# The third tile of each round searched by its folded half-rows, folded two rounds ahead on VectorE

## The diff under test

Tile 2 is folded like the others, by VectorE itself: `fold_rest(r)` takes the maximum and the minimum of the two half-rows, the first half read from PSUM (`s_ps`), the second from the copy in SBUF. It runs at the end of VectorE's round r - 2, after `kth`. The search then treats all three tiles alike, 288 wide. TensorE's tile 0 waits for the fold of the tile 2 before it, which still reads `s_ps`. For rounds 0 and 1 the folds stand at the start and within round 0.

```diff
@@ -65,7 +65,7 @@
 LATE_SUMS = 2
 DIFFERENCES = (1, 1, 0, 0, 1, 1, 2, 2)
 TOP_BUFS = 3
-CHAIN_STEPS = CHAIN * GROUP + SMALL_CHAIN * FOLDED
+CHAIN_STEPS = (CHAIN + SMALL_CHAIN) * GROUP
 
 TOKENS = BATCH * SEQ
 D = HEADS * HEAD
...
@@ -505,7 +505,8 @@
             fall = hb("fall", [P, FOLDED, HALF])
             upper = hb("upper", [P, FOLD_BUFS, FOLDED, HALF])
             lower = hb("lower", [P, FOLD_BUFS, FOLDED, HALF])
-            work = hb("work", [P, SEQ])
+            rest_upper = hb("rest_upper", [P, AHEAD, HALF])
+            rest_lower = hb("rest_lower", [P, AHEAD, HALF])
             top = hb("top", [P, TOP_BUFS, GROUP, TOP_STEP * TOPK])
             smaller = hb("smaller", [P, GROUP, TOPK // 2 + 1])
             kth = hb("kth", [P, TOP_BUFS, GROUP])
...
@@ -1160,6 +1161,14 @@
                 dve.wait_ge(sum_step, r + 1)
                 nc.vector.reciprocal(inverse[:, r % 2, :], full_sum[:, r % 2, :]).then_inc(inverses_ready, 1)
 
+            def fold_rest(r):
+
+
+                wait_apart(dve, passed, scores_copied, scored(r, FOLDED))
+                for part, larger in ((rest_upper, ALU.max), (rest_lower, ALU.min)):
+                    nc.vector.tensor_tensor(part[:, r % AHEAD, :], s_ps[:, 0, 0:HALF],
+                                            scores[:, r % RING, FOLDED, HALF:SEQ], larger).then_inc(rest_step, 1)
+
             def one_round(r):
                 slot, steps = r % FOLD_BUFS, [r * CHAIN_STEPS]
 
...
@@ -1174,34 +1183,29 @@
                     steps[0] += 1
                     return steps[0]
 
-                def full(k, before):
-                    if k == 0:
-
-                        wait_apart(dve, passed, scores_copied, scored(r, FOLDED))
-                    return select(k, scores[:, r % RING, FOLDED, :] if k < 2 else work[:, :], work[:, :],
-                                  best_eight(r, FOLDED, k // 2), before)
-
-                upper_at, lower_at, full_at = [0] * FOLDED, [0] * FOLDED, 0
-                if r == 0:
-                    for k in range(CHAIN):
-                        full_at = full(k, full_at)
-                for k in range(CHAIN):
-                    if k < 2:
-
-                        wait_apart(dve, passed, fold_step, r * 3 + (1 if k == 0 else 3))
-                    for i in range(FOLDED):
-                        part = upper[:, slot, i, :]
+                orders = ((FOLDED,), range(FOLDED)) if r == 0 else (range(GROUP),)
+                upper_at, lower_at = [0] * GROUP, [0] * GROUP
+                for order, k in itertools.product(orders, range(CHAIN)):
+                    for i in order:
+                        if k < 2 and i == 0:
+
+                            wait_apart(dve, passed, fold_step, r * 3 + (1 if k == 0 else 3))
+                        if k == 0 and i == FOLDED:
+                            wait_apart(dve, passed, rest_step, r * 2 + 1)
+                        part = upper[:, slot, i, :] if i < FOLDED else rest_upper[:, r % AHEAD, :]
                         upper_at[i] = select(k, part, part, best_eight(r, i, k // 2), upper_at[i])
                         if k == INVERSE_AT + 1 and i == 0 and r > LATE_SUMS:
                             inverses(r - 1)
-                    if r > 0:
-                        full_at = full(k, full_at)
-                    if k == 0:
-
-                        wait_apart(dve, passed, fold_step, r * 3 + 2)
-                    for i in range(FOLDED if k < SMALL_CHAIN else 0):
-                        part = lower[:, slot, i, :]
+                    for i in order if k < SMALL_CHAIN else ():
+                        if k == 0 and i == 0:
+
+                            wait_apart(dve, passed, fold_step, r * 3 + 2)
+                        if k == 0 and i == FOLDED:
+                            wait_apart(dve, passed, rest_step, r * 2 + 2)
+                        part = lower[:, slot, i, :] if i < FOLDED else rest_lower[:, r % AHEAD, :]
                         lower_at[i] = select(k, part, part, best_eight_lower(r, i, k // 2), lower_at[i])
+                    if r == 0 and k == SMALL_CHAIN and 0 in order:
+                        fold_rest(1)
                     if k == INVERSE_AT and r > LATE_SUMS:
                         full_sums(r - 1)
 
...
@@ -1211,12 +1215,15 @@
                                         AX.X, ALU.min).then_inc(pair_step, 1)
                 dve.wait_ge(pair_step, r + 1)
                 nc.vector.tensor_reduce(kth[:, r % TOP_BUFS, :], smaller[:, :, :], AX.X, ALU.max).then_inc(kth_ready, 1)
+                if in_range(r + AHEAD):
+                    fold_rest(r + AHEAD)
                 if 1 <= r <= LATE_SUMS:
                     full_sums(r - 1)
                     inverses(r - 1)
 
-            dve.wait_ge(top_pads_ready, 2)
+            dve.wait_ge(top_pads_ready, 1)
             dve.wait_ge(sum_pads_ready, 1)
+            fold_rest(0)
             for r in range(ROUNDS):
                 one_round(r)
 
...
@@ -1371,6 +1378,9 @@
                     if (r, i) != (0, 2):
 
                         wait_apart(pe, passed, scores_copied, other)
+                    if i == 0 and r != 1:
+
+                        wait_apart(pe, passed, rest_step, max(r, 1) * 2)
                 if i < 2:
 
                     keys = k_sb[:, slot, HALF:SEQ] if i == 0 else k_diff[:, r % PPB, :]
...
@@ -1534,6 +1544,7 @@
                 if r == COUNT_AT:
 
                     pe.wait_ge(scores_copied, ROUNDS * GROUP)
+                    wait_apart(pe, passed, rest_step, ROUNDS * 2)
                     count_tokens(nc, pe, shared, early_part, early, s_ps[:, 0, :])
             for item in round_items(RECTIFY_LAST) + round_items(TURN_LAST):
                 moe_group(*item[1:])
```

More of the change, by code:

```diff
@@ L575, in program @@
         rest_pads_ready = sem("rest_pads_ready")
+        rest_step = sem("rest_step")
         pair_step = sem("pair_step")
@@ L754, in _ @@
             nc.gpsimd.memset(top[:, :, :, 1:2], HUGE).then_inc(top_pads_ready, 1)
-            nc.gpsimd.memset(top[:, :, FOLDED:GROUP, 3:TOPK + 2:TOP_STEP], -HUGE).then_inc(top_pads_ready, 1)
             nc.gpsimd.memset(sums[:, :, :, 1:2], EPS).then_inc(sum_pads_ready, 1)
```

## What the kernel has to compute

```python
def _attn_ref(q, k, v):                 # q, k, v: (4, 8, 576, 64)
    scores = scale * np.matmul(q, k.transpose(0, 1, 3, 2))
    kth = np.partition(scores, -32, axis=-1)[..., -32:-31]
    mask = scores >= kth
    scores = np.where(mask, scores, -1000000000.0)
    scores = scores - np.max(scores, axis=-1, keepdims=True)
    attn = np.exp(scores)
    attn = attn / (np.sum(attn, axis=-1, keepdims=True) + 1e-09)
    return np.matmul(attn, v)

x = attn_out as 2304 rows of 512
x = np.maximum(np.maximum(x @ w1, x @ w2), x @ w3) @ w_out          # w: 512 x 768, w_out: 768 x 512
logits = x @ w_gate + modality_bias[modality_id]                    # 8 experts
out[i] = gate[i] * (np.maximum(x[i] @ w1[e], 0) @ w2[e])            # e = argmax of the logits, w: 512 x 1024 x 512
```

## Where the time went without the edit

| | |
|---|---|
| time | 941.1 us, median of 3 (940.96 to 941.2) |
| profiled execution | 940.93 us, its span 939.3 us |
| chain that ended last, by engine | PE 82%, issue 6%, DVE 5%, ACT 4%, POOL 3% |

### One profiled run, no edit

The page is one execution under the profiler, slowest core; times in us unless marked ns, Lnnn a source line. Parts: engine busy times, 40 slices in busy tenths (PEclk is TensorE's granted clock), DMA queues, the critical chain, the costliest instruction groups (busy, mean ns, idle before and its releaser), DMA issues.

```text
span 939.3 us, 17673 instructions
## 1 busy us (share of the span) xinstructions
PE 893.5 (95%) x5132; PEld 690.4 (74%) x5133; DVE 719.3 (77%) x2191; ACT 566.0 (60%) x1274; POOL 618.3 (66%) x592
## 2 busy tenths in 40 slices
PE   5698989999999999999999999999999999999997
PEld 2354958668685777759686786858686898998996
DVE  6999999999999999999999999999803721251211
ACT  3776778678777787778786787766532321332221
POOL 7989888877877798868888778774552421231221
PEclk9799999999999999999999999999999999999999
DMA  8612112321212212121211221111052161116110
GB/s 268 209 46 60 48 47 68 97 83 46 70 47 58 67 49 69 44 72 57 58 57 46 82 59 56 48 37 37 16 157 93 46 225 42 48 36 233 45 56 33
DMA packets 69270, 70.84 MB, mean 75 GB/s; under 512 B 15456, under 2 KB 50560, under 8 KB 69184
## 3 DMA queue, kind: packets, MB, share of 16 engines
q1 hardware_dynamic: 65264, 59.44, 20.9%
q0 software_dynamic: 3920, 10.40, 3.5%
HBM read 59.05 MB, written 10.76 MB: 74 GB/s over the span
## 4 chain that ended last, share of the span: by engine, by line
PE 82%; issue 6%; DVE 5%; ACT 4%; POOL 3%; DMA 0%; SPq 0%; DVEq 0%; POOLq 0%; ACTq 0%
PE m_ps L1443 19%; PE m_ps L1525 11%; PE m_ps L1469 9%; PE o_ps L1416 8%; PE s_ps L1508 8%; PE t_ps L1400 6%; PE m_ps L1457 6%; PE s_ps L1383 4%; PE o_ps L1508 3%; PE s_ps L1378 3%; DVE top L1171 2%; PE t_ps L1378 2%; PE m_ps L1476 2%; PE m_ps L1462 1%; PE t_ps L1497 1%
## 5 line engine op out<-in xcount | busy, mean ns | idle before, releaser
L823 POOL TENSOR_TENSOR scores<-scores,below 128x576 f32<-128x576 f32 x144 | 182.6, 1283 | 90.0 <-ACT below L961 89.6
L1443 PE MATMUL m_ps<-xT,w_sb 128*128 128x192 f32 x1152 | 200.6, 328 | 1.6 <-ACT xT L1003 1.6
L1443 PEld LDWEIGHTS m_ps<-xT,w_sb 128*128 128x128 f32 x1152 | 185.5, 190 | 5.6 <-issue 3.6
L1171 DVE MAX8 top<-upper 128x8 f32<-128x288 f32 x384 | 159.3, 448 | 0.3 <-issue 0.3
L996 ACT COPY probsT<-t_ps 128x384 f32<-128x384 f32 x240 | 106.6, 492 | 38.3 <-PE t_ps L1400 38.3
L1173 DVE MATCH_REPLACE8 upper<-top,upper 128x288 f32<-128x288 f32 x288 | 125.4, 443 | 0.2 <-issue 0.2
L831 POOL TENSOR_SCALAR probs<-probs,inverse 128x576 f32<-128x576 f32 x144 | 105.1, 748 | 30.9 <-DVE inverse L1161 30.7
L1400 PEld LDWEIGHTS t_ps<-ident,probs 128*128 128x128 f32 x720 | 86.1, 141 | 44.8 <-issue 20.7
L1400 PE MATMUL t_ps<-ident,probs 128*128 128x128 f32 x720 | 103.6, 275 | 13.0 <-ACT probsT L996 11.8
L969 ACT ACTIVATE probs<-scores,shift 128x576 f32<-128x576 f32 x144 | 111.9, 784 | 2.3 <-POOL scores L823 1.8
L961 ACT ACTIVATE below<-scores,steep_kth 128x576 bf16<-128x576 f32 x144 | 109.4, 777 | 2.2
(11 more groups left out here) (208 smaller groups left out, 1749.9 us busy)
## 6 DMA issues: line engine op xcount, KB each, us to landing
k_sb<-keys_t SPq DMA_DIRECT2D x48, 288.0 KB, 2.6
v_sb<-values SPq DMA_DIRECT2D x48, 256.0 KB, 2.7
raw<-e_w SPq DMA_DIRECT2D x12, 1024.0 KB, 5.3
maxout_rows<-x_rows SPq DMA_DIRECT2D x18, 256.0 KB, 2.2
q_sb<-queries_t SPq DMA_DIRECT2D x48, 64.0 KB, 2.5
w_sb<-w SPq DMA_DIRECT2D x2, 1536.0 KB, 8.5
q_rest<-queries_t SPq DMA_DIRECT2D x96, 16.0 KB, 2.3
v_sb<-values SPq DMA_DIRECT2D x48, 32.0 KB, 2.6
```

Of the source, the lines that this page charges most:

```text
L823: nc.gpsimd.tensor_tensor(scores[:, r % RING, i, :], scores[:, r % RING, i, :], below[:, i, :], ALU.subtract).then_inc(masked_ready, 1)
L1171: nc.vector.max(best, src).then_inc(topk_step, 1)
L1443: ins = nc.tensor.matmul(dst[:, a * BLK:(a + 1) * BLK], w_sb[:, w, c, (first + a) * P:(first + a + 1) * P], xT[:, m % 2, c, b % SPAN * BLK ...
```

## Timing with the edit

New time over old: 1.016, so slower.

The changed kernel takes 955.91 us (median of 6 runs, 954.88 to 957.6) against 941.05 us for the kernel before: 14.9 us slower, ratio 1.016 (95% interval 1.0147 to 1.0173). Lines of the file moved: tile 0's scores are now L1388, the fold is L1169, `kth` L1217.

The account below looks back on a forecast made before the run. TensorE was taken to set the pace, about 13.65 us a round against 13.35 for VectorE alone. Five stalls of TensorE, 8 us together, on the kernel before's 941.05 us led to a forecast of 948.5 us, range 942.5 to 953.

Parts of the forecast that it names:

- the steady wait: TensorE's first score tile, after its two short rounds, waits for VectorE's two new passes: 1.8 us less about 0.2.
- VectorE's gain: VectorE's round: seven wide passes removed (4.8 us), ten narrow (3.9) and two half-row passes (0.8) added, about 0.1 us left.
- 5 x 1.6 = 8 us: TensorE stalls at about 130, 241 to 251, 360, 470 and 579 us, 8 us in all, nothing giving it back.
- The other side that was named: VectorE's round shortened by 0.3 us, its lead covering TensorE's wait: 937 us; chance 0.12 of faster by over 0.2%.

## Looking back

### Why the prediction was wrong

The change folds the third score tile on VectorE, with one half read from PSUM, and so TensorE may not overwrite that PSUM tile before VectorE has done the fold at the end of its round. The main cause of the loss is this new wait of TensorE on VectorE. Put alone into the kernel before, as one semaphore wait on `kth` and with no work added, it took the time from 941.1 to 949.5 us. With the folds read from SBUF and no wait the changed kernel took 946.1 us, against 955.9 with wait and PSUM read; and with the first three rounds left as before, 943.5 without the wait and 954.6 with it. So the wait costs 8.4 us by itself, and these two pairs of kernels differ by 9.8 and 11.1 us, out of 14.9. In both pairs the kernel without the wait reads SBUF, where the fold passes took up to 1.67 us beside GpSimd and not 0.46, so the wait with its fold passes may cost more than the pairs show. No run has the PSUM read without the wait, as TensorE could then overwrite the scores before they are read. The PSUM read itself is not the cost: with the wait kept and both halves read from SBUF the kernel took 978.8 us.

- **Direction and mechanism of the steady wait: right.** The prediction said that VectorE saves little, that it isn't the limit, and that TensorE, whose rounds are uneven, would stand at the first score tile of a round behind its two short rounds. In the changed kernel's trace it stands there for 1.42 us each time; the place that the prediction worked from (251.33 us in the kernel before) is at 260.13 us. TensorE's start slips by 1.5 us each time; 1.6 had been predicted.
- **VectorE's gain: undersized, and without effect.** Predicted 0.1 us a round, measured 0.22 (13.13 against 13.35 us). With the wait gone, and VectorE's rounds 13.28 us apart as the folds then read SBUF, nothing came of it: TensorE took 109.2 us for eight rounds with the new search as with the old.
- **The step that failed was the sum of the stalls, "5 x 1.6 = 8 us".** The prediction counted five stalls of TensorE, of 1.6 us each, and nothing else (added to 941.1 us they give 949.1; it put down 948.5). Three terms were missing or too small, by the traces of the profiled executions, whose spans differ by 16.7 us.
  - *The first 160 us were mis-sized.* They were put down as one stall of 1.6 us at about 130. There VectorE set the pace (its thresholds, `kth`, came 13.35 us apart), and TensorE ran ahead of it: it began round 6 at 86.69 us while VectorE ended the round before at 90.22, and round 9 at 127.83 with VectorE's end at 130.28. The wait takes that head start away. By its round 11 TensorE was 7.3 us late; with the old search in the first three rounds, but the wait kept, 4.4 us (161.37 against 156.96); with the wait alone in the kernel before, 3.3 us (160.23).
  - *The folds at the start were not counted.* VectorE must fold round 1's tile inside round 0 and round 2's right behind it, and the latter's scores come late because TensorE waits for the former. VectorE waited 2.52 us and started its round 1 at 27.98 us instead of 23.02. Leaving the first three rounds as before gained 2.9 us in the profiled execution, 1.3 in the medians; without any wait of TensorE on VectorE it gained 2.6 (946.1 against 943.5).
  - *The clock was not counted.* Of the four stalls of 1.42 us behind round 11, each with another pause of 1.15 us just ahead of it, three were followed by the lower clock level (0.57 to 0.58 over 4 us), and the next round took 16.09 us instead of 14.83. Behind the fourth the clock stayed, and the round took 14.46. Net, that is 3.4 us. The Trainium skill, "TensorE: Matmul & The Clock Gate", "What's actually happening", says that the slow clock is the default and activity releases it. The trace agrees so far as all three falls of the clock after 140 us came within 1.1 us behind the end of such a stall, while in the kernel before, with the pause of 1.15 us alone, the clock stayed at 1.00.
- **Put together:** 7.3 us by round 11, four stalls of 1.5 us, and 3.4 us for the clock make the 16.7 us of the profiled execution; the medians differ by 14.9.
- **The other side that was named**, a VectorE faster by 0.3 us a round whose lead covers the wait, didn't come about. VectorE's gain doesn't build up to a lead, since VectorE itself waits for ScalarE's exponentials. Its waits for them from 140 to 660 us (us in total, times, longest), in the kernel before and in the changed one:

```profile
DVE full_sum L1156 <- ACT probs L969: 8.8, 13, 2.1
DVE full_sum L1157 <- ACT probs L970: 27.8, 24, 2.8
```

What VectorE gains is spent there. That ScalarE is held back by TensorE's order of work is likely, but no run isolates it.

Left open: how the first rounds' loss divides among the wait, the fold passes and the clock, as the traces compared differ in their clock levels; and the single runs of the two kernels that differ only in the start overlap (951.4 to 955.9 and 954.9 to 957.6 us).

### What to carry to other kernels

Before a pass moves from reading an engine's copy to reading PSUM itself, count who may now be held up: the reader becomes an owner of the buffer, and its lateness becomes the writer's. Compare the two engines at every round of the pattern and in the first rounds too, not at their mean: here a wait that is free in most rounds cost 8.4 us alone, though from 400 to 600 us the writer had been idle for only 1.4% of the time, and the reader was not the limit there. A saving on an engine that waits for others already only lengthens its waits.

### What the runs showed of the hardware that was not expected

A VectorE tensor_tensor on 128x288 f32 with both inputs in SBUF takes 0.45 us alone and up to 1.67 us when GpSimd works on SBUF at that time; with one input in PSUM all 96 took 0.447 to 0.461 us. GpSimd pays as well: its scaling of the probabilities took 748 ns on average in the kernel before, 754 with one fold input in PSUM, and 889 with both in SBUF and no wait; there the 82 passes beside a fold took 996 ns on average, the other 62 747. This makes the PSUM read of the change the cheaper one for VectorE: with the wait kept, reading SBUF took 978.8 us instead of 955.9.

In the changed kernel, pauses of TensorE of 1.42 us, each with one of 1.15 us ended about 2 us before it, were followed by a granted clock of 1.2 GHz in three of five like places and of 2.4 GHz in the other two. With the wait alone, pauses of 0.98 us behind the same pause of 1.15 us had the like: the round behind two of the five took 16.09 us, behind the other three 14.45. The runs don't show what decides between the places.
